# At most three input transfers in flight during local attention

## What was changed

Before each load of load_order() from the fourth on, SyncE also waits until the load three places ahead in that order has landed. The loads behind load_order(), of the two vectors and the later chunks, are as they were.

```diff
+IN_FLIGHT = 3
...
-            for what, n in load_order():
+            def landed(what, n):
+
+                if what == "qk":
+                    sp.wait_ge(qk_in[n % QK_RING], 16 * (n // QK_RING + 1))
+                elif what == "v":
+                    sp.wait_ge(v_in[n % V_RING], 16 * (n // V_RING + 1))
+                else:
+                    sp.wait_ge(raw_in[RAW_SLOT[n]], 16 * RAW_TIMES[n])
+
+            order = load_order()
+            for k, (what, n) in enumerate(order):
+                if k >= IN_FLIGHT:
+                    landed(*order[k - IN_FLIGHT])
                 {"qk": load_qk, "v": load_v, "chunk": load_chunk}[what](n)
```

## The program it belongs to

```python
def reference(**kwargs):
    attn_out = _attn_ref(q, k, v, mem_k, mem_v)    # B, H, S, D = 2, 8, 768, 64
    x = attn_out.transpose(0, 2, 1, 3).reshape(B, S, H * D)
    x = _moe_ref(x=x, **moe_kwargs)
    return _moe2_ref(x=x, **moe2_kwargs)

# _attn_ref, for each chunk c of 32 queries: keys are 8 memory keys and 16 + 32 + 8 of the sequence
scores = scale * np.matmul(q_c, k_full.transpose(0, 1, 3, 2))
a = np.exp(scores - max); a = a / (sum(a) + 1e-09)
out[:, :, c_start:c_end] = np.matmul(a, v_full)

# _moe_ref: w_in 512 x 1024, w_sg 768 x 768, w_out 512 x 512
h = gelu(x @ w_in); u, v = h[..., :512], h[..., 512:]
v_n = layernorm(v) * g_ln
gated = u * (np.einsum('ts,bsd->btd', w_sg, v_n) + b_sg[None, :, None])
x = x + gated @ w_out

# _moe2_ref: w_in 512 x 1024, 3 taps, w_out 1024 x 512
h = relu(x @ w_in); gate = sigmoid(conv3(h, conv_w))
out = (h * gate) @ w_out
```

## Baseline

| what | us |
|---|---|
| median of 3 runs | 330.79 (330.13 to 330.81) |
| the profiled execution's own time | 330.98 |
| its span | 329.2 |
| PE busy | 319.9 (97%) |
| DVE busy | 176.1 (54%) |
| ACT busy | 146.5 (45%) |
| POOL busy | 113.1 (34%) |

### Its profile

One profiled execution on the slowest core, in us unless ns is written; L12 is line 12 of the kernel. 1 busy time (PEld: TensorE's weight loads), 2 busy tenths in 40 slices (PEclk: granted clock), 3 DMA queues, 4 the chain that ended last, 5 costly groups with the idle time before them and its releaser, 6 DMA issues.

```text
span 329.2 us, 6525 instructions
## 1 busy us (share of the span) xinstructions
PE 319.9 (97%) x2730; PEld 293.2 (89%) x2730; DVE 176.1 (54%) x274; ACT 146.5 (45%) x254; POOL 113.1 (34%) x131
## 2 busy tenths in 40 slices
PE   7869999999999999999999999999999999999996
PEld 3557988888889999999999999999999988888886
DVE  3654544555288579975434334899999970000000
ACT  3746555455578551000032225988888841010101
POOL 4554454222169878752378780000000000000000
PEclk9989999999999999999999999999999999999999
DMA  7995477442140001200012220021110002010101
GB/s 240 410 383 210 146 238 243 161 147 77 56 114 0 2 1 32 66 33 0 2 32 77 68 80 5 30 63 34 33 32 2 0 3 96 32 64 34 64 32 65
DMA packets 11261, 28.02 MB, mean 85 GB/s; under 512 B 1504, under 2 KB 1760, under 8 KB 11232
## 3 DMA queue, kind: packets, MB, share of 16 engines
q1 hardware_dynamic: 11232, 27.61, 24.4%
HBM read 24.46 MB, written 3.15 MB: 84 GB/s over the span
## 4 chain that ended last, share of the span: by engine, by line
PE 94%; DMA 2%; issue 1%; ACT 1%; DVE 1%; SPq 0%
PE psum L440 85%; PE psum L560 4%; PE psum L502 2%; DMA qk_sb<-qk 2%; PE psum L538 2%; PE psum L489 1%; ACT at_sb L899 0%; DVE rowsum L716 0%; DVE x_r L730 0%; DVE x_r L728 0%; ACT wv_r L373 0%; ACT a_sb L891 0%; DVE x_r L767 0%; SPq L398 0%; ACT at_sb L958 0%
## 5 line engine op out<-in xcount | busy, mean ns | idle before, releaser
L440 PE MATMUL psum<-y_r,i_hi 128*128 128x384 f32 x256 | 64.9, 334 | 0.0
L440 PE MATMUL psum<-sg_r,vn_r 128*128 128x384 f32 x288 | 50.1, 334 | 0.0
L440 PEld LDWEIGHTS psum<-sg_r,vn_r 128*128 128x128 f32 x288 | 49.9, 188 | 0.0
L440 PEld LDWEIGHTS psum<-y_r,i_hi 128*128 128x128 f32 x256 | 46.2, 188 | 0.0
L440 PE MATMUL psum<-y_r,i_lo 128*128 128x384 f32 x128 | 42.8, 334 | 0.0
L1050 ACT ACTIVATE y_r<-yw 128x384 fp32r<-128x384 f32 x16 | 8.4, 526 | 62.4 <-DVE yw L843 62.4
L440 PE MATMUL psum<-x_r,wu_r 128*128 128x384 f32 x192 | 35.9, 339 | 0.0
L440 PE MATMUL psum<-gated_r,wo_r 128*128 128x384 f32 x192 | 33.4, 334 | 0.0
L440 PE MATMUL psum<-wv_r,x_r 128*128 128x512 f32 x132 | 33.1, 400 | 0.2 <-DVE x_r L730 0.2
L440 PEld LDWEIGHTS psum<-gated_r,wo_r 128*128 128x128 f32 x192 | 33.3, 188 | 0.0
L440 PEld LDWEIGHTS psum<-x_r,wu_r 128*128 128x128 f32 x192 | 33.0, 188 | 0.2
(11 more groups left out here) (102 smaller groups left out, 538.7 us busy)
## 6 DMA issues: line engine op xcount, KB each, us to landing
raw<-weights SPq DMA_DIRECT2D x29, 256.0 KB, 2.7
qk_sb<-qk SPq DMA_DIRECT2D x11, 656.0 KB, 6.3
v_sb<-v_win SPq DMA_DIRECT2D x12, 512.0 KB, 4.0
result<-ob SPq DMA_DIRECT2D x11, 256.0 KB, 2.0
raw_e<-weights SPq DMA_DIRECT2D x8, 256.0 KB, 7.9
qk_sb<-qk SPq DMA_DIRECT2D x2, 328.0 KB, 3.3
b_bc<-b_sg SPq DMA_DIRECT2D x1, 384.0 KB, 4.0
result<-ob SPq DMA_DIRECT2D x2, 128.0 KB, 1.7
```

The costliest lines, as they stand in the source:

```text
L440: last = nc.tensor.matmul(psum[0:m, bank, 0:n], stat(a, t), mov(b, t), start=(t == 0 and i == 0), stop=(t == tiles - 1 and i == 2))
```

## A guess before measuring

The prediction took TensorE to set the span, with the opening's order bound by transfers. From 330.8 us it took 2.3 for the earlier fetch and added 0.4 for shorter queues: 328.9 us, between 327.2 and 331.5.

## On the chip

Run time went up by 0.91%.

| what | before | after |
|---|---|---|
| median, us | 330.52 (330.13 to 330.81, 4 runs) | 333.41 (333.08 to 334.03, 4 runs) |
| ratio | | 1.0091, 95% interval 1.0070 to 1.0111 |
| profiled execution, its own time | 330.98 | 333.08 |
| its span | 329.2 | 331.3 |
| TensorE busy | 319.9 | 321.1 |

The kernel became slower by 2.9 us. The same comparison was made once more (10 runs against 19): 333.09 us against 331.14, ratio 1.0055, interval 1.0037 to 1.0073.

What follows compares the result with a forecast made beforehand.

Steps and rivals of the forecast that it cites:

- The step from long landing times to crowded loads: Opening: 7.1 us to land a 656 KB load, 7.9 a chunk, means transfer-bound; first loads may land about 1 us sooner.
- The step from a shorter queue to an instruction fetch 3 us sooner: Scores of tile 3: at most about 1.9 MB queued instead of 3 MB brings the fetch some 3 us sooner.
- The step that chunks and the later loads of qk and values, though issued later, cost nothing net: Opening: chunk 1 issued at about 7 us, qk 2 at about 10, landing 14 to 15 against need at 15.13; net nothing.
- the forecast's way to the other side: Opening: qk 2 or v 1 lands 1.5 us late, the fetch stall stays, kernel takes 332.3 us; slower given 0.17.
- a gain of 2.3 us: Scores of tile 3: most of the 2.52 us wait goes; up to 2.3 us kept, as transposes of tile 2 need p_sb.
- 0.4 us against it: Cost of 0.4 us added for shorter queues that no longer fill the engines.
- The step that from 30 us on the load three places ahead has long landed, so that no new wait comes: From about 30 us on: SyncE waits for free buffers anyway, so no new wait is expected there.

## Looking back

### Why the prediction was wrong

The forecast was 328.9 us (327.2 to 331.5), 0.6% faster; the kernel took 333.41 us against 330.52, 0.9% slower.

**The main cause.** Three transfers in flight do not keep the DMA engines at work in the opening. Between 8 and 12 us they moved 183 GB/s where the kernel before moved 416, so the second load of values landed at 18.59 instead of 15.22 us and TensorE began the values of tile 1 at 18.64 instead of 16.54 us. In all five profiles of kernels with three in flight in the opening this step began at 18.0 to 19.9 us; in the three whose opening had no limit or a limit of six, at 16.2 to 16.6 us. The times follow: the limit kept in the opening alone cost 3.7 us (334.73 against 331.05, interval 2.2 to 5.3 us from four runs), the limit kept everywhere but there cost nothing that was measured (330.99 against 331.05), and six in flight instead of three brought the time to 331.69 against 331.14. That the limit costs by its hold on the opening is shown by these three; that it does so through late data is read from TensorE's waits.

**The step from long landing times to crowded loads.** The forecast took 7.1 us to landing for a load of qk and 7.9 us for a chunk as a sign that loads slow one another, and expected the first ones 1 us sooner. These numbers were the age of a load in a queue served in order. When the second load of qk landed, seven loads had been issued behind it in the kernel before and two in the changed one; it landed at 8.03 instead of 8.38 us, 0.35 us sooner, and in the other four profiles with three in flight in the opening at 7.89 to 9.03 us. A shorter time from issue to landing (3.8 us for a chunk instead of 7.9) came from a later issue. The Trainium skill, "DMA: Bandwidth & Descriptors", section "Queues, rings and completion order", says that each DMA engine consumes the descriptors of a ring in order; the landings agree, for every load of the opening landed in order of issue.

**The step from a shorter queue to an instruction fetch 3 us sooner.** The forecast of a gain rested on this step, and it failed. Here is that fetch in all eight profiles: the bytes of loads issued and not landed when it started, its start, and how long after TensorE had entered the block of 256 instructions before.

```
kernel                                    MB out   start, us   after entry, us
before                                     2.5      18.51        3.22
six in flight                              2.2      18.03        3.04
limit from the 13th load on                0.8      17.47        2.11
limit in the opening alone                 1.7      20.18        3.14
changed                                    1.2      19.04        3.18
changed, second profile                    1.2      20.19        2.45
changed, 26 instructions more ahead        1.2      19.06        2.16
changed, values cut to 1/4 from tile 3     1.2      19.75        1.87
```

With three in flight in the opening the fetch started at 19.0 to 20.2 us in all five profiles, with the opening unlimited or limited to six at 17.5 to 18.5 us: it never came sooner. Counted from TensorE's entry into the block it took 3.0 to 3.2 us with 1.7 MB or more out and 1.9 to 3.2 us with 1.2 MB or less: a shorter queue may save up to 1.4 us, not 3 us, and with three in flight TensorE entered that block 0.5 to 2.9 us later than in the other three profiles. The Trainium skill, in the same section on queues, says that a DMA engine takes turns between the queues that have work; by that rule a fetch would not wait for the whole load queue. The first trace of the change, with 3.18 us at half the bytes, agrees; the shorter delays of other profiles leave room for some effect of the traffic. That the wait was an instruction fetch was right: with 26 more instructions ahead of the same work the wait came 13 matmuls earlier in the program, at the same count. The 2.5 us on "issue" vanished from the list of waits because TensorE, held up by data, reached the place at 21.3 us, after the fetch had ended at 19.99 us.

**The step that chunks and the later loads of qk and values, though issued later, cost nothing net.** Here the term was mis-sized. The third load of qk landed at 15.48 us, later than the 14 to 15 us reckoned but hidden in this profile; in the other four profiles with three in flight in the opening it landed at 16.7 to 17.6 us, and TensorE waited 0.65 to 1.89 us for it. The second load of values, 3.4 us later than before, had no term in the sum and was named only in the forecast's way to the other side; it cost a wait of 2.08 us, after one of 1.2 us for the split of a late chunk. The sum had a gain of 2.3 us and 0.4 us against it; measured was no gain and a loss of 2.9 us, and of 2.0 us when it was repeated. The way to the other side (a load held back, the fetch no earlier, 332.3 us) was the right mechanism, 1.1 us too low.

**The step that from 30 us on the load three places ahead has long landed, so that no new wait comes.** It failed in the profiled execution. Between 30 and 62 us SyncE waited 10.3 us in total for landings. TensorE stood level with the kernel before at 27.1 us and then waited 0.87 and 0.85 us for instructions at 37.2 and 53.1 us. For the blocks entered near 37 and 45 us the kernel before had its fetch after 0.31 and 0.22 us, the changed one after 4.59 and 6.07 us. With the limit in the opening alone these two were 4.8 and 5.1 us, so SyncE's later waits are not needed for them. Leftover traffic does not explain them either: in that run nothing moved from 41.0 to 42.8 us, and TensorE entered the first of the two blocks at 41.9 us. These waits change from run to run: with 26 more instructions ahead of the same work they were absent in the profile, and in a second profile of the changed kernel one of 1.0 us fell at another place and 0.3 us remained. Whether they belong to the loss in every execution is not known.

**A term that the forecast left out: the clock after a wait.** In the kernel before the granted clock of TensorE fell to its lower level (1.2 GHz) at 21.7 us, 0.8 us after the 2.52 us wait had ended, and rose again at 25.1 us. In all eight profiles the first fall came during a wait of TensorE of 1 us or more or within 2.1 us behind one, though not every such wait was followed by a fall. It cost much in one case: with the limit from the 13th load on, twelve large products took 5.30 us instead of 3.00 us after a wait of 2.7 us. Most of the loss is not due to it: in executions with a mean granted clock of 0.994 or 0.995 the changed kernel took 333.2 us (8 runs) against 331.2 us (15 runs).

**What stays open.** How the 2 to 3 us divide between late data and fetches cannot be said from one profile of each kernel: fetch waits of up to 3.2 us at 20 and 30 us came and went in kernels of nearly equal time, and four of the eight profiled executions lay 1.3 to 2.7 us above the median of their kernel. In the first profile late data and the missing fetch wait balance at 27.1 us and the rest is fetches; in the second the changed kernel is already 1.0 us behind there, at 28.0 us. What makes a fetch late in its block is open as well.

### What to carry to other kernels

A long time from issue to landing does not say that a load is slowed by those behind it; compare landing times in order of issue, and if they follow at the full rate, a limit on what is in flight can only empty the queue. A limit must hold enough bytes to cover the time from issue to landing at full rate. An estimate from this case: 409 GB/s (10 to 20 us of the kernel before) times the 2.7 us in which a chunk usually lands is 1.1 MB, and three chunks are 0.8 MB; three loads were too few here and six were nearly enough. Waits on "issue" that stand a multiple of 256 entries apart in an engine's stream were fetches here; count the entries between two of them before putting them down to anything else. And read the granted clock behind a wait: the wait can cost more than its length.

### What was not expected of the hardware

In the opening and the attention stage an instruction fetch started between 0.14 and 7.8 us after TensorE had entered the block before, and the bytes queued do not explain it. In the kernel before it took 0.31 us at 36.9 us, with the DMA engines idle; with the limit in the opening alone it took 4.8 us at 41.9 us, with the engines idle as well. In the block that the kernel before enters at 118.0 us, it started 18.4 to 18.9 us later in all eight profiles, with no load outstanding at the start. A shift of TensorE's program by 26 instructions turned 4.6 and 6.1 us into 1.6 and 2.4 us, so the place in the program seems to matter; no run shows why.

The granted clock of TensorE fell to its lower level once in seven profiles and twice in one, between 17.9 and 33.3 us, for 3.4 or 6.8 us each time, near a wait of TensorE of 1 us or more; the fall at the very end of a kernel is left aside.
